# Attention, mixture of experts and a dense layer in one kernel: score pieces, buffers of the early tiles, load queues and the last tile's step

### What does this kernel compute?

```
scores = q @ k.T / sqrt(64); decay from cumsum(log(clip(f)))      # 32 heads, 576 x 576, width 64
attn   = softmax(where(causal, scores + decay)) ; x = attn @ v    # x becomes 2304 tokens x 512
logits = normed(x) @ normed(expert_emb).T / tau                   # 8 experts, the best one is taken
h      = relu(x[mask] @ w1[e]); out[mask] = gate * (h @ w2[e])    # 512 -> 1024 -> 512
y      = softplus(out @ w_in) @ w_out                             # 512 -> 2048 -> 512
```

### What does the change do?

- The widest block begins at column 1280 of PSUM and is made in pieces of 256 and 320 columns; the 256-column block begins at 1024. In each unit all blocks' products come first, then the masks. Only the first product into a bank clears it.
- Tile 1's hidden rows have buffers of their own, `hTh_early` and `hTl_early`. ScalarE copies its high part before it waits for tile 0's second product. VectorE makes tile 0's low part four table steps sooner.
- Expert 1's chunks 1 to 3 are loaded by SyncE, behind the loads of the early tiles. Of the eight stores of zeros three (it was one) come before the load of tile 2, five after it, with semaphores of their own. The load of tile 3 doesn't wait for them.
- The loop ends before the last tile. Its step is written out: hidden transposes of the tile before, first product of the last, the dense rows' transposes in three banks (6, 7, 4), second product of the tile before, hidden transposes of the last, dense products. The transposes of a tile that doesn't exist, its load, its split and its token copy are gone. The table has two more entries.
- The first three loads of `y_raw` go from SyncE's queue to ScalarE's, behind stream 7, where they wait for 12 stored tiles and for all zeros. SyncE's later loads wait for `y_rows` as well.

```diff
-SCOL = [0, 1600, 128, 512, 1024]
+SCOL = [0, 1024, 128, 512, 1280]
...
+        hTh_early = at("hTh_early", [P, FC1, P], F32R, WK + 22 * KB)
+        hTl_early = at("hTl_early", [P, FC1, P], F32R, WK + 36096)
...
@@ sync
+            sp.wait_ge(scores_ready, NU * NH)
+            sp.wait_ge(kl_done, NH)
+            sp.wait_ge(ve_in, NH // 2)
+            for c in (1, 2, 3):
+                src, dst = expert_chunk(1, c)
+                sp.dma_start(dst, src).then_inc(raw_loaded[c], 16)
             sp.wait_ge(zrow_ready, 1)
-            store_zeros([0])
+            store_zeros(range(3), zeros_first)
...
-            sp.wait_ge(zeros_stored, 16 * (EARLY_TILES + 1))
+            sp.wait_ge(zeros_first, 16 * 3)
             sp.dma_start(x_raws[0][:, :], xs_dram[bass.ds(early, P), :]).then_inc(x_loaded, 16)
-            store_zeros(range(1, E))
+            store_zeros(range(3, E), zeros_rest)
...
             sp.wait_ge(tab_ready, 1)
-            sp.wait_ge(zeros_stored, 16 * (EARLY_TILES + E))
             load_x(3)
+            sp.wait_ge(zeros_rest, 16 * (E - 3))
...
-            with sp.Fori(3, used) as t:
+            with sp.Fori(3, last) as t:
                 load_x(t + 1)
                 store_y(t - 2)
-            assert GT + E - 1 + EARLY_TILES <= OT - 2
-            sp.wait_ge(y_stored, 16 * (OT - 2))
-            for k in range(GT):
-                load_y(0, k)
-            store_y(last - 1)
+            before = sp.value_load(tab[0:1, TAB_BEFORE:TAB_BEFORE + 1], min_val=OT - 2, max_val=TILES - 2)
+            second = sp.value_load(tab[0:1, TAB_SECOND:TAB_SECOND + 1], min_val=OT - 3, max_val=TILES - 3)
+            store_y(second)
+            store_y(before)
             store_y(last)
...
                     sp.wait_ge(yT_ready, GT * (g - 1) + k + 1)
+                    sp.wait_ge(y_rows, GT * (g - 1) + k + 1)
                     load_y(g, k)
@@ scalar
-                    act.wait_ge(scores_ready, NU * NH)
-                    act.wait_ge(kl_done, NH)
-                    act.wait_ge(ve_in, NH // 2)
-                    for c in (1, 2, 3):
-                        src, dst = expert_chunk(1, c)
-                        act.dma_start(dst, src).then_inc(raw_loaded[c], 16)
...
-                if t > 0:
-                    act.wait_ge(mm2_done, t)
+                hi = (hTh, hTh_early)[t]
...
+            early_hidden_high(1)
             act.wait_ge(mm2_done, 1)
             act.activation(y_sb[:, 0:DM], bank(EARLY_W2[0]), ACT.Copy, scale=tile_meta[:, 0, 1:2]).then_inc(y_ready, 1)
-            early_hidden_high(1)
...
             stream(7, 1, 7, end_of(5), last_chunk)
+            act.wait_ge(y_stored, 16 * (GT + E - 1 + EARLY_TILES))
+            act.wait_ge(zeros_first, 16 * 3)
+            act.wait_ge(zeros_rest, 16 * (E - 3))
+            for k in range(GT):
+                act.dma_start(y_raw[:, k, :], ys_dram[k * P:k * P + P, :]).then_inc(y_loaded[k], 16)
@@ vector
             then(nv.tensor_tensor_scan(end_e, tiles_e, zeros_r[:, 0, 0:E], 0.0, ALU.add, ALU.add))
+            early_hidden_low(0)
...
-            early_hidden_low(0)
...
+            then(nv.tensor_scalar(tab[:, TAB_BEFORE:TAB_BEFORE + 1], last_tile[0:1, 0:1], float(EARLY_TILES - 1), None, ALU.add))
+            then(nv.tensor_scalar(tab[:, TAB_SECOND:TAB_SECOND + 1], last_tile[0:1, 0:1], float(EARLY_TILES - 2), None, ALU.add))
...
-            used = dve.value_load(tab[0:1, TAB_END + E - 1:TAB_END + E], min_val=OT, max_val=TILES)
             dve.wait_ge(tab_ready, 1)
+            last = dve.value_load(tab[0:1, TAB_LAST:TAB_LAST + 1], min_val=OT - 1, max_val=TILES - 1)
             early_hidden_low(1)
...
-            with dve.Fori(3, used) as t:
+            with dve.Fori(3, last) as t:
...
+            hidden_split(before)
+            relu(last)
...
             for k in range(GT):
+                y_split(0, 0, k)
+            y_meta(before)
+            y_copy(before)
+            hidden_split(last)
+            for k in range(GT):
                 y_row(0, 0, k)
-            for k in range(GT):
-                y_split(0, 0, k)
-            hidden_split(last)
             unit(0, 0)
@@ tensor
+                    opened = set()
                     for i in blocks:
                         w, a, d = WIDTH[i], SCOL[i], START[i]
-                        pieces = [(0, w)] if w <= 512 else [(0, 512), (512, w)]
+                        pieces = [(0, w)] if w <= 512 else [(0, 256), (256, w)]
                         for n, (q, k) in enumerate(passes):
                             for lo, hi in pieces:
-                                pe.matmul(ps[:, a + lo:a + hi], q[:, d:d + P], k[:, lo:hi], start=(n == 0), stop=(n == 1 and hi <= d), **kw)
+                                pe.matmul(ps[:, a + lo:a + hi], q[:, d:d + P], k[:, lo:hi], start=(n == 0 and (a + lo) // 512 not in opened), stop=(n == 1 and hi <= d), **kw)
+                                opened.add((a + lo) // 512)
+                    for i in blocks:
+                        w, a, d = WIDTH[i], SCOL[i], START[i]
                         ins = pe.matmul(ps[:, a + d:a + w], identb[:, :], maskb[:, 0:w - d], start=False, stop=True, **kw)
...
-            with pe.Fori(3, used) as t:
+            with pe.Fori(3, last) as t:
...
+            h_turn(before)
+            times_w1(last, s_last, w_last)
...
-            y_turn(0, 0)
-            y_turn(0, 1)
+            for k in range(GT):
+                y_turn(0, k)
+            times_w2(before, s_before, w_before)
             h_turn(last)
-            y_turn(0, 2)
             pe.wait_ge(wl_done, wl_count(8, CHUNKS - 1))
             times_in(0, 0, 0)
```

34 lines of the change are left out of this document (20 added, 14 removed).

### What did one profiled run look like?

One profiled execution on the slowest core, in us unless ns is written; L12 is line 12 of the kernel. 1 busy time (PEld: TensorE's weight loads), 2 busy tenths in 40 slices (PEclk: granted clock), 3 DMA queues, 4 the chain that ended last, 5 costly groups with the idle time before them and its releaser, 6 DMA issues.

```text
span 976.5 us, 17180 instructions
## 1 busy us (share of the span) xinstructions
PE 946.0 (97%) x5544; PEld 822.2 (84%) x5545; DVE 562.9 (58%) x1149; ACT 404.1 (41%) x694; POOL 321.1 (33%) x169
## 2 busy tenths in 40 slices
PE   7999999999997999999999899999999999999997
PEld 4888888888885788888888789989989999999896
DVE  7567667787764875765666754344434443443433
ACT  6566666767444313113331343333333333333332
POOL 7355464452306855534776330000100100100101
PEclk9999999999999999999999999999999999999999
DMA  6665654467246655616666110010000000000000
GB/s 150 181 155 120 158 152 117 105 185 188 65 156 224 241 169 175 215 56 190 210 217 204 71 55 22 1 44 23 33 22 12 32 22 11 32 0 0 33 1 33
DMA packets 56300, 99.51 MB, mean 102 GB/s; under 512 B 23680, under 2 KB 23680, under 8 KB 55744
## 3 DMA queue, kind: packets, MB, share of 16 engines
q1 hardware_dynamic: 37728, 47.52, 18.2%
q10 hardware_dynamic: 15616, 41.96, 13.5%
q0 software_dynamic: 2912, 9.46, 2.7%
HBM read 81.14 MB, written 17.75 MB: 101 GB/s over the span
## 4 chain that ended last, share of the span: by engine, by line
PE 86%; DVE 5%; DMA 4%; issue 2%; SPq 1%; ACT 1%; POOL 1%; ACTq 0%; POOLq 0%; DVEq 0%
PE ps L1601 20%; PE ps L1614 20%; PE ps L1547 10%; PE ps L1379 9%; PE ps L1527 9%; PE ps L1340 6%; PE ps L1363 5%; PE ps L1396 2%; PE ps L1536 2%; DMA x_raw<-xs_dram 2%; DVE tile_meta L1206 1%; DMA vT_ring<-vT 1%; PE ps L1341 1%; PE ps L1588 1%; PE ps L1509 1%
## 5 line engine op out<-in xcount | busy, mean ns | idle before, releaser
L1614 PE MATMUL ps<-W,ghl 128*128 128x512 f32 x864 | 215.4, 394 | 1.3 <-DVE ghl L1268 1.3
L538 POOL TENSOR_TENSOR W<-raw,W 128x2048 fp32r<-128x2048 f32 x36 | 165.2, 4615 | 112.4 <-ACT W L772 112.4
L1601 PE MATMUL ps<-yTh,W 128*128 128x384 f32 x768 | 197.6, 338 | 1.6 <-DVE yTl L1256 1.6
L1614 PEld LDWEIGHTS ps<-W,ghl 128*128 128x128 f32 x864 | 160.4, 188 | 32.0 <-DVE ghl L1268 1.6
L1262 DVE SCALAR_TENSOR_TENSOR sp_a<-ps,sp_a 128x384 f32<-128x384 f32 x96 | 53.5, 557 | 208.6 <-ACT sp_a L801 208.6
L797 ACT ACTIVATE sp_a<-ps 128x384 f32<-128x384 f32 x96 | 47.3, 492 | 258.5 <-PE ps L1601 254.7
L1601 PEld LDWEIGHTS ps<-yTh,W 128*128 128x128 f32 x768 | 139.9, 188 | 8.8 <-issue 1.8
L576 POOL DMA_INDIRECT out<-out_sb,out_row x18 | 17.3, 960 | 380.9 <-DVE out_sb L1281 378.8
L772 ACT CAST W<-raw 128x2048 fp32r<-128x2048 f32 x36 | 67.1, 1908 | 181.3 <-PE ps L1547 65.7
L1601 PE MATMUL ps<-yTl,W 128*128 128x384 f32 x384 | 129.4, 337 | 0.0
L1379 PE MATMUL ps<-v_ring,pT_sb 128*128 128x100 f32 (+1 forms) x960 | 119.5, 266 | 0.9 <-DVE lgh L911 0.9
(11 more groups left out here) (266 smaller groups left out, 1308.1 us busy)
## 6 DMA issues: line engine op xcount, KB each, us to landing
raw<-w ACTq DMA_DIRECT2D x28, 1024.0 KB, 6.3
qk_raw<-qkT SPq DMA_DIRECT2D x64, 288.0 KB, 4.4
x_raw<-xs_dram SPq DMA_DIRECT2D x21, 257.0 KB, 4.7
ys_dram<-y_sb SPq DMA_DIRECT2D x21, 256.5 KB, 6.3
y_raw<-ys_dram SPq DMA_DIRECT2D x18, 256.5 KB, 2.7
vT_ring<-vT SPq DMA_DIRECT2D x16, 288.0 KB, 4.5
v_ring<-v SPq DMA_DIRECT2D x32, 128.0 KB, 4.0
first_raw<-w ACTq DMA_DIRECT2D x4, 1024.0 KB, 5.5
```

What stands on the lines that cost most here:

```text
L538: pool.tensor_tensor(wcols(par, 1, c), RAW[c][:, :], wcols(par, 0, c).bitcast(F32), ALU.subtract).then_inc(wl_done, 1)
L1601: ins = pe.matmul(bank(f_ % 2, GN), W[:, a:a + P], y[par][:, c, :], start=(m == 0), stop=(m == 3 * DC - 1))
L1614: ins = pe.matmul(bank(2 + k), ghl[:, (f_ + 2) % 4, part, k * P:k * P + P], W[:, a:a + DM], start=(f_ == 0 and m == 0), stop=(f_ == FC2 - ...
```

### How long did it take before?

| | us |
|---|---|
| median of 3 runs | 979.6 (977.2 to 979.97) |
| the profiled execution's own time | 978.26 |
| span of its trace, first to last instruction | 976.5 |
| TensorE busy | 946.0 (97% of the span) |
| VectorE busy | 562.9 (58%) |
| ScalarE busy | 404.1 (41%) |
| GpSimd busy | 321.1 (33%) |
| mean granted TensorE clock | 0.994 |

### What happened to the run time?

Run time went down by 1.6%.

The changed kernel takes 963.39 us (median of 4 runs, 962.55 to 965.2), the kernel before 979.59 us (median of 4, 977.2 to 979.97): a ratio of 0.984, 95% interval 0.982 to 0.986. The forecast was 963.0 us, range 957 to 970. The profiled execution took 963.48 us, span 961.4, against 978.26 and 976.5 before: 15.1 us less in the spans where the prediction had 16.6.

A forecast was written before the change was run, and what follows sets the result against it. TensorE was taken to bound the kernel, nearly always busy outside three places. Scores 5.6, early tiles 4.6 and last tile 6.4 us sum to 16.6 us, giving a 963.0 us median (-1.7%), range 957 to 970.

The forecast's parts named there:

- Heads: Attention scores: new widths and mask places save 0.20 us in each of 28 heads, 5.6 us.
- The widths' 0.07: Widest score block: pieces of 256 and 320 columns instead of 512 and 64 save 0.07 us a head.
- the two masks, at 0.07 each: Scores: in two of three units a mask moved from between blocks to behind another mask saves 0.07 us.
- dear first piece: Scores: the first piece behind a mask costs 0.08 us more than its columns would.
- Early tiles: Start of the expert stage: four TensorE waits removed or shortened, 4.6 us, ends 3.4 and 6.9.
- if held: Early tiles, at tile 4: GpSimd's fourth operation holds VectorE's token copy; gain 3.5 us, otherwise 5.6.
- fourth rival: Expert loop: two copies held in one tile cost 3.3 us a tile; eight such tiles give 989.4 us; chance 0.02.
- Last tile: Between expert loop and dense layer: work laid under products saves 6.05 us, dropped transposes 0.35, together 6.4 us.
- fifth rival: Early and last tile: waits only change their releaser, the scores alone count; 974.0 us, chance 0.03.
- First rival: Scores give nothing, pieces and masks cost what they did; 968.6 us, chance 0.14.
- Second: GpSimd hold replaces a removed wait, early tiles (-1.1 us) and first softplus (-4.6); 968.7 us, chance 0.11.
- Third: Whole kernel: nothing is held and masks are nearly free; 7.5 + 6.9 + 6.4 gives 958.8 us, chance 0.10.

The follow-up runs named there:

- e1: The kernel before with only the new widths and places of the two blocks (256 + 320 columns), masks where they were; 977.29 us.
- e6: The kernel before, with the first three dense-row transposes waiting for their load alone, not for VectorE's copy of the row numbers; 980.51 us.
- e4: The changed kernel, but tile 3's load waits again for the last five stores of zeros; 965.2 us.
- e13: The changed kernel with the masks of the first unit alone back behind their own blocks; 963.27 us.
- e7: The changed kernel with ScalarE's cast of chunk 3 of w_out moved behind softplus steps 2 and 3; 961.11 us.
- e5: The changed kernel with expert 1's three loads back on ScalarE's queue; 966.52 us.
- e12: The changed kernel with the edits of e11, and the first unit's 384-column block before its 128-column block; 962.69 us.
- e2: The kernel before with only the masks moved behind all of a unit's blocks, widths as they were; 978.38 us.
- e8: The changed kernel with 48 small unused products added ahead of a group of transposes in head 1; 962.72 us.
- e9: The changed kernel with tile 1's low part ahead of the last table entries, and tile 3's rows loaded into the second early buffer before five zero stores; 965.36 us.
- e11: The changed kernel with the edits of both e7 and e9; 963.33 us.
- e3: The changed kernel with one shared pair of hidden buffers for both early tiles, and ScalarE's old wait and order; 968.15 us.

### Why was the prediction right, and where not?

**Heads: 5.6 us forecast, 3.6 measured.** The widths' 0.07 was right (e1: 0.07). Of the two masks, at 0.07 each, the first unit's gave 0.016 and the last unit's 0.10. The failed step is "each such mask costs 0.05 us to the next start plus the 0.08 of the dear first piece": the dear first piece is due to any narrow product ahead, the 128-column block too, so in the first unit it stayed. The sum a step, 0.21 forecast and 0.18 measured, is off by little. The heads that give nothing were mis-sized: three routing heads gave 0.00 and two 0.10, the other 24 some 0.18 each, 4.5 us in all; and head 2, which was among the 30 that I counted (only heads 0 and 1 were left out), took 0.84 us more. (The 3.6 us are what is left with 0.08 lost ahead of head 2.) Head 2's part is no work of the change: the stretches 27 to 30 and 30 to 33 us by stage, the kernel before first and then the changed one:

```profile
27.00:30.00 3.00, 3.00 (x14) 2.28 (x14) 1.38 (x4) 0.34 (x2) 0.00 (x0) 0.64 0.58 139
30.00:33.00 3.00, 3.00 (x29) 2.88 (x29) 2.23 (x5) 1.38 (x4) 0.00 (x0) 1.00 1.04 269
```

```profile
27.00:30.00 3.00, 3.00 (x13) 2.17 (x12) 1.06 (x4) 0.27 (x1) 0.00 (x1) 0.50 0.56 124
30.00:33.00 3.00, 3.00 (x23) 2.91 (x23) 1.65 (x3) 0.57 (x2) 0.00 (x0) 0.75 1.07 230
```

They differ in the clock (0.64 and 1.00 against 0.50 and 0.75). Over the runs this step takes 9.14 to 10.68 us with no relation to the edits (e6 and the kernel before are the same program there: 10.68 and 9.47), and follows the time at half clock inside it: 1.8 us of it in e4 (9.14), 2.1 in the kernel before (9.47), 4.4 in the changed one (10.31), 4.7 in e6 (10.68).

**Early tiles: 4.6 forecast, 4.5 measured.** The first two waits gave 0.8 + 1.4 = 2.2 (2.1 forecast), and the late one is as named: table, then 0.96 us of a register read (0.9 taken), then the subtraction. For tile 3 the chain is as forecast, token copy held to GpSimd's first end, load right behind it, at 304.25 against 308.1 - 3.6 = 304.5. But the transfer took 5.98 us where I had 4.9, so 1.6 us and not 2.5 came by tile 3. At tile 4 the copy was not held, which I had priced at 5.6 in all; with the late transfer and the 1.27 us of issue still there it is 4.5. The middle value was right because two errors met. The branch "if held" can be read too, in e13 and e7: their tiles are 0.85 us longer, so 3.6 us in place of 4.5, where I had 3.5. The step between the branches is thus 0.85 us and not 2.1.

**The loop: nothing forecast, 0.95 us measured.** The kernel before has a late start there, which isn't in the changed one's trace: a product starts 1.11 us after the four transposes ahead of it, 0.76 more than the usual 0.35.

```profile
402.90 0.60 PE L1509 MATMUL ps<-ident,x_raw 128*128 128x128 f32 x4
404.01 0.72 PE L1547 MATMUL ps<-W,hTh 128*128 x2 [0.52 <-issue]
```

VectorE and GpSimd just before it:

```profile
393.26 2.47 DVE L1206 COPY tile_meta<-x_raw 128x2 f32 x1
395.65 4.66 DVE L1213 COPY y_sb<-tile_meta 128x2 f32 x1
...
403.12 0.69 DVE L1185 TENSOR_TENSOR hTl<-ps,hTh 128x512 fp32r<-128x512 f32 x1
...
386.50 18.34 POOL L538 TENSOR_TENSOR W<-raw,W 128x2048 fp32r<-128x2048 f32 x4 [3.41 <-ACT W L772]
```

GpSimd's second and third operations end at 386.50 + 2 x 4.585 = 395.7 and at 400.3. The first copy is held to the one, the second to the other, and the splits of the hidden rows end at 403.81, 0.2 us ahead of the late product. So the fourth rival's two holds in one tile stand in the kernel before itself, against the prediction's "the stretch has no such stall now", and cost 0.76 us, not 3.3: the first hold is only 2.5 us long, not 4.6. Where it is shorter still (0.86 and 4.44 us at 330.35 in this trace, 0.72 and 4.64 at 323.84 in e4) the pair costs under 0.1 us. The same pair at the same tile, and an interval of 13.13 to 13.17 us between two tiles' transposes instead of 12.37, are in the traces of the kernel before, e6, e5 and e12. In the other ten the second copy at this tile takes its free 0.15 us. e1 and e2, with the loop of the kernel before, don't have it, and e5 and e12, with the changed one, do: so these 0.76 us are no work of the change; the other 0.2 are several small differences that I did not follow.

**Last tile: 6.4 forecast, 6.1 measured.** No idle time, full clock, the first subtraction free by 1.2 us, the 1.31 us wait kept: each as said. e6 confirms that the place counts and not the wait alone, so the fifth rival falls. How much of the 6.1 is the full clock alone was not separated.

**The sum.** 3.6 + 4.5 + 0.95 + 6.1 = 15.1 in the profiled executions, against 16.6 forecast. Two parts of it are not the change's, head 2's -0.84 and the loop's 0.95, and they cancel. The median of all runs still met the forecast (963.39, 963.0), because the medians differ by 16.2 and the profiled ones by 14.8: the agreement to 0.4 us is luck of the runs. Where the other 1.4 us come from was not tested, but the traces point at the clock. e1, e2 and e6 have the kernel before's code in the early tiles, and the same wait of 2.65 us for tile 1's low part; their clock falls to half behind it and again in the wait for tile 3's rows, ten microseconds in all, and from tile 0's second product to tile 4's rows they take 36.2 to 36.4 us, where the profiled kernel before, at full clock, takes 33.7. The changed kernel, e13, e7 and e8 take 29.9 to 30.1, none at half clock. The mean granted clock of the kernel before was 0.985 to 0.991 in 16 of the 17 executions beside the experiments, 0.994 in the profiled one; the changed kernel's four have 0.992 to 0.995. So the shorter waits seem to save clock too, a gain that the prediction did not have.

First rival: out, the step is 0.18 shorter. Second: neither hold came in this trace, but the one in the early tiles, which it priced at 1.1 us, did in e13 and e7, at 0.85; at the softplus the distance was 1.2 us. Third: out. Fourth: its mechanism is real, but in one or two tiles (the kernel before, e4 to e7, e9, e12 and e13), and at a quarter of its price or less where the clock stays full.

### What carries over to other kernels?

Price a product by its neighbours: where each piece loads its own weights, a narrow one makes the next wide one 0.05 to 0.08 us dearer, so two edits that each remove one narrow neighbour give little alone and more together. Work that must be done between two stages is best laid under a product that is there anyway; making its wait shorter moved it to the next one (e6: 1.5 of 6.1 us). And a small VectorE copy beside long GpSimd operations has no price of its own, only a phase: look at which operation it will meet before moving what leads up to it (0.4 us too late cost a whole one in e4). Where a copy lands on the end of an operation, the same program goes either way, and one trace can't tell; look for a second trace with the same code in that stretch.

### What did the runs show of the hardware?

- A 128-column product costs 0.16 us behind narrow ones and 0.06 behind a 384-column one; a wide one's start distance is 0.05 to 0.08 longer behind a narrow one (e12, first unit, and the table above).
- VectorE operations that GpSimd holds are not only copies of two elements (0.84 to 4.67 us, 0.15 free): a cast from SBUF to SBUF took 2.49 (0.36 free), a subtraction 4.83 (0.56 free). Splits that read PSUM kept their 0.68 or 0.69 us beside the same GpSimd work.
- Two held copies in one tile cost TensorE far less than their length: 0.8 us for 2.5 and 4.7 us of copies (in the loop of the kernel before, e5, e6 and e12), under 0.1 for 0.7 to 0.9 and 4.4 to 4.6 (the kernel before, e4), 0.85 for the same behind late rows (e7, e13). A copy that started 0.06 us ahead of the end of a GpSimd operation was held for the whole next one in four traces (e7, e9, e12, e13) and not in three (the changed kernel, e8, e11), in the same code.
- The same instructions of head 2 took from 9.14 to 10.68 us over fourteen traces, by how long TensorE was granted half its clock; keeping it full for three microseconds more ahead of the step (e8) did not shorten it.
- Waits of TensorE in the early tiles brought its clock down for a few microseconds in some traces (2.58 and 3.73 us in e3, 4.15 in e9, 2.32 in e11, 2.65 and over 3.5 in e1, e2 and e6) and not in others (2.65 and 2.91 in the kernel before, 2.38 in e4). The same wait of 2.65 us stands on both sides. Where the product next to the wait is one of four 128-column transposes, it shows at once: 0.66 us at full clock, 1.10 or 1.11 at half.
